# Splitting the weights of seven steps in the prologue, and the first keys in two transfers

### Which function is being tuned?

```python
# q, k, v: (4, 8, 768, 48), beta: (4, 8, 768)
k_n = k / (np.linalg.norm(k, axis=-1, keepdims=True) + 1e-06)
for t in range(S):
    kt, vt, bt = (k_n[:, :, t], v[:, :, t], beta[:, :, t, None])
    y[:, :, t] = np.einsum('bhd,bhde->bhe', q[:, :, t], state)
    v_old = np.einsum('bhde,bhd->bhe', state, kt)
    state = state + bt[:, :, :, None] * np.einsum('bhd,bhe->bhde', kt, vt - v_old)
x = y as (3072, 384)
h = x @ moe_w_in;  x = np.where(h > 0.0, h, np.exp(np.minimum(h, 0.0)) - 1.0) @ moe_w_out   # 384 -> 2048 -> 384
h = x @ moe2_w_in; y = (h * (1.0 / (1.0 + np.exp(-1.702 * h)))) @ moe2_w_out
```

### Which lines change?

The weights of steps 12 to 18 (`EARLY`) are no longer split beside steps 9 to 15 of block 0. They are loaded in the prologue into four places (two in `out_sb`, two in `k_sb`, free at that time), split there with the high part by ScalarE and the low part by GpSimd, into four places in `x_hi` and `x_lo`, and stored to DRAM. Block 0 then loads the parts of these steps from DRAM, as the later blocks do. The tokens' transfer of block 0 comes after these loads and stores. The first keys are loaded in two transfers of half the pairs each, with a semaphore each. The rings of raw weights count only the steps that are still split beside block 0.

```diff
@@ -28,7 +28,10 @@
 RAW_RING, SPLIT_RING = 4, 5
 AHEAD = 3
 LOW_BY_DVE = range(7, 25)
-LATE_LOW = {FC - 2: [], FC - 1: [FC - 2 + AHEAD, FC - 1 + AHEAD]}
+EARLY = range(12, 19)
+PLACES = 4
+SPLIT_STEPS = [s for s in range(STEPS) if s not in EARLY]
+LATE_LOW = {FC - 2: [], FC - 1: [s for s in (FC - 2 + AHEAD, FC - 1 + AHEAD) if s not in EARLY]}
 GELU_SCALE = 1.702
 
 
@@ -124,7 +127,13 @@
     outputs, states = [("yT", b) for b in ALL], [("state", n) for n in range(len(HALVES))]
 
     read = keys + [("source", (n, part)) for part in range(2) for n in range(SUBS)]
-    read += [("lanes", 0)] + [("norms", n) for n in (1, 2)] + [("lanes", 1), ("lanes", 2)] + [("values", b) for b in ALL]
+    read += [("lanes", 0)] + [("norms", n) for n in (1, 2)] + [("lanes", 1), ("lanes", 2)]
+    read += [("early_hi", 0), ("early_hi", 1)]
+    for n in range(len(EARLY)):
+        read += [("early_hi", n + 2)] * (n + 2 < len(EARLY))
+        if n % 2 == 1:
+            read += [("values", n // 2)]
+    read += [("values", b) for b in range(len(EARLY) // 2, B)]
     read += [("clear", n) for n in range(CLEARS)]
     read += [("columns", r) for r in column_groups(23)] + [("inverse", n) for n in range(2)] + [("place", n) for n in range(SUBS)]
     read += [("solve", (0, first)), ("solve", (0, second)), ("gramQ", 0)]
@@ -277,8 +286,23 @@
 
 def loads_to_ring(s, it):
 
+
     at = it * STEPS + s
-    return sum(n % SPLIT_RING == at % SPLIT_RING for n in range(STEPS, at + 1))
+    return sum(n % SPLIT_RING == at % SPLIT_RING for n in [*EARLY, *range(STEPS, at + 1)] if n <= at)
+
+
+def stored_from_ring(s):
+
+    return sum(n % SPLIT_RING == s % SPLIT_RING for n in SPLIT_STEPS if n <= s)
+
+
+def splits_before(s):
+
+    return sum(n < s for n in SPLIT_STEPS)
+
+
+def first_block_loads(s, it):
+    return isinstance(it, int) and it == 0 and s not in EARLY
 
 
 def g_user_before(s):
@@ -346,6 +370,10 @@
         g_hi = sb("g_hi", [P, G_RING, TOK], F32R)
         g_lo = sb("g_lo", [P, G_RING, TOK], F32R)
         out_sb = sb("out_sb", [P, DC, TOK])
+        early_raw = [x[:, i * 2 * HD:(i + 1) * 2 * HD].rearrange("p (m n) -> p m n", m=2)
+                     for x in (out_sb[:].rearrange("p c t -> p (c t)"), k_sb[:]) for i in range(2)]
+        early_parts = [x[:, i, :, :].rearrange("p c t -> p (c t)").rearrange("p (m w n) -> p m w n", m=2, w=2)
+                       for i in (1, 0) for x in (x_hi, x_lo)]
 
         slot = [ctx.enter_context(nc.psum_tensor(f"slot{i}", [P, 512], F32)) for i in range(BANKS)]
         h_ps = [ctx.enter_context(nc.psum_tensor(f"h_ps{i}", [P, TOK], F32)) for i in range(2)]
...
...
...
@@ -441,7 +478,9 @@
                 if it:
                     sp.wait_ge(slot_filled, filled_before(it - 1) + 1 + max(
                         n for n, x in enumerate(table(it - 1).slots) if x[0] in ("gramK", "gramQ", "resid")))
-                sp.dma_start(kq_t[:, :, 0, :], k_t[it, :, :, :]).then_inc(kt_in, 16)
+                for n, arrived in enumerate(kt_in):
+                    pairs = slice(n * PAIRS // 2, (n + 1) * PAIRS // 2)
+                    sp.dma_start(kq_t[:, pairs, 0, :], k_t[it, :, pairs, :]).then_inc(arrived, 16)
 
             def load_attention(it):
 
@@ -453,15 +492,15 @@
 
             def load_weights(s):
 
-                ring = s % RAW_RING
+                ring = splits_before(s) % RAW_RING
                 sp.dma_start(w_raw[:, ring, 0:HD], w_in[s, :, :]).then_inc(w_in_sem[ring], 16)
                 sp.dma_start(w_raw[:, ring, HD:2 * HD], w_out[s, :, :]).then_inc(w_in_sem[ring], 16)
 
             def store_parts(s):
 
                 low_done(sp, s)
-                if s + RAW_RING < STEPS:
-                    load_weights(s + RAW_RING)
+                if splits_before(s) + RAW_RING < len(SPLIT_STEPS):
+                    load_weights(SPLIT_STEPS[splits_before(s) + RAW_RING])
                 sp.dma_start(w_parts[s, :, :, :, :], w_hl[:, :, s % SPLIT_RING, :, :].bitcast(F32)).then_inc(
                     w_stored[s % SPLIT_RING], 16)
 
@@ -472,10 +511,13 @@
                     sp.wait_ge(h_ready, it * STEPS + s - SPLIT_RING + 1)
                 else:
                     sp.wait_ge(y_done, CREDIT + it * STEPS + s - SPLIT_RING + 1)
+                if it == 0:
+                    sp.wait_ge(w_stored[ring], 16 * stored_from_ring(s - SPLIT_RING))
+                    sp.wait_ge(early_stored[EARLY.index(s) % PLACES], 16 * (EARLY.index(s) // PLACES + 1))
                 if it == 1 and s < SPLIT_RING:
-                    sp.wait_ge(w_stored[ring], 16 * ((STEPS - 1 - ring) // SPLIT_RING + 1))
-                if it == 1:
-                    sp.wait_ge(w_stored[s % SPLIT_RING], 16 * (s // SPLIT_RING + 1))
+                    sp.wait_ge(w_stored[ring], 16 * stored_from_ring(max(n for n in range(STEPS) if n % SPLIT_RING == ring)))
+                if it == 1 and s not in EARLY:
+                    sp.wait_ge(w_stored[s % SPLIT_RING], 16 * stored_from_ring(s))
                 sp.dma_start(w_hl[:, which, ring, :, :].bitcast(F32), w_parts[s, :, which, :, :]).then_inc(
                     w_parts_in[which][ring], 16)
 
@@ -499,10 +541,10 @@
                         load_keys(it + 2)
                     if s == 3 and not (isinstance(it, int) and it == 0):
                         store_out(it - 1)
-                    if first and s + AHEAD < STEPS:
+                    if first and s + AHEAD in SPLIT_STEPS:
                         store_parts(s + AHEAD)
                     for which, ahead in ((0, s + SPLIT_RING), (1, s + SPLIT_RING - 2)):
-                        if not first and ahead < STEPS:
+                        if not first_block_loads(ahead, it) and ahead < STEPS:
                             load_parts(which, ahead, it)
                         elif left >= 1 and ahead >= STEPS:
                             load_parts(which, ahead - STEPS, it + 1)
@@ -512,9 +554,26 @@
             load_attention(0)
             for s in range(AHEAD, RAW_RING):
                 load_weights(s)
-            load_tokens(0)
+
+            def load_early(n):
+
+                if n >= PLACES:
+                    sp.wait_ge(early_low_ready, n - PLACES + 1)
+                raw = early_raw[n % PLACES]
+                for m, w in enumerate((w_in, w_out)):
+                    sp.dma_start(raw[:, m, :], w[EARLY[n], :, :]).then_inc(early_in[n % PLACES], 16)
+
+            for n in range(PLACES):
+                load_early(n)
             for s in range(AHEAD):
                 store_parts(s)
+            for n, s in enumerate(EARLY):
+                sp.wait_ge(early_low_ready, n + 1)
+                sp.dma_start(w_parts[s, :, :, :, :], early_parts[n % PLACES].bitcast(F32)).then_inc(early_stored[n % PLACES], 16)
+                if n + PLACES < len(EARLY):
+                    load_early(n + PLACES)
+            sp.wait_ge(early_low_ready, len(EARLY))
+            load_tokens(0)
             layers(0, 2)
             for it in range(1, BLOCKS - 2):
                 layers(it, 2)
@@ -558,20 +617,29 @@
 
             def split_low(s):
 
-                pool.wait_ge(w_hi_ready, s + 1)
+                pool.wait_ge(w_hi_ready, splits_before(s) + 1)
                 nc.gpsimd.tensor_tensor(w_hl[:, :, s % SPLIT_RING, 1, :],
-                                        w_raw[:, s % RAW_RING, :].rearrange("p (m n) -> p m n", m=2),
+                                        w_raw[:, splits_before(s) % RAW_RING, :].rearrange("p (m n) -> p m n", m=2),
                                         w_hl[:, :, s % SPLIT_RING, 0, :].bitcast(F32), ALU.subtract).then_inc(w_lo_ready_pool, 1)
 
             def layers(it, left):
                 for s in range(STEPS):
-                    if isinstance(it, int) and it == 0 and s + AHEAD < STEPS and s + AHEAD not in LOW_BY_DVE:
+                    if isinstance(it, int) and it == 0 and s + AHEAD in SPLIT_STEPS and s + AHEAD not in LOW_BY_DVE:
                         split_low(s + AHEAD)
                     if left >= 1 and s == 5:
                         roots(it + 1)
 
+            def early_low(n):
+
+                pool.wait_ge(early_hi_ready, n + 1)
+                raw, parts = early_raw[n % PLACES], early_parts[n % PLACES]
+                nc.gpsimd.tensor_tensor(parts[:, :, 1, :], raw,
+                                        parts[:, :, 0, :].bitcast(F32), ALU.subtract).then_inc(early_low_ready, 1)
+
             for s in range(AHEAD):
                 split_low(s)
+            for n in range(len(EARLY)):
+                early_low(n)
             layers(0, 2)
             for it in range(1, BLOCKS - 2):
                 layers(it, 2)
@@ -624,8 +692,18 @@
                         last = nc.scalar.copy(u_sb[SUB * r:SUB * r + SUB, b * H:(b + 1) * H, 0:D],
                                               ps[SUB * b:SUB * b + SUB, 0:HD].rearrange("p (h e) -> p h e", e=D))
                     last.then_inc(slot_read_act, 1)
+                if stage == "early_hi":
+
```

(51 more changed lines are left out.)

### Where does the old version spend its time?

The page is one execution under the profiler, slowest core; times in us unless marked ns, Lnnn a source line. Parts: engine busy times, 40 slices in busy tenths (PEclk is TensorE's granted clock), DMA queues, the critical chain, the costliest instruction groups (busy, mean ns, idle before and its releaser), DMA issues.

```text
span 1010.4 us, 23261 instructions
## 1 busy us (share of the span) xinstructions
PE 973.5 (96%) x9598; PEld 792.0 (78%) x9598; DVE 626.8 (62%) x1514; ACT 485.3 (48%) x760; POOL 60.0 (6%) x36
## 2 busy tenths in 40 slices
PE   4599998999999999999999999999999999999998
PEld 4477877787788887788878788878788878888887
DVE  6967799635687644677754578754568864433433
ACT  5346664743654533554443464363365353344432
POOL 4002200220100000020000020000020000000000
PEclk9699999999999999999999999999999999999999
DMA  9036767866675755665854777664766565576662
GB/s 318 32 89 231 261 227 252 278 232 210 209 192 168 215 158 157 216 204 143 253 152 123 249 211 193 199 173 128 243 192 192 167 172 143 146 224 194 191 198 65
DMA packets 71016, 191.93 MB, mean 190 GB/s; under 512 B 8192, under 2 KB 16384, under 8 KB 69376
## 3 DMA queue, kind: packets, MB, share of 16 engines
q1 hardware_dynamic: 70912, 190.44, 61.4%
HBM read 160.53 MB, written 29.88 MB: 188 GB/s over the span
## 4 chain that ended last, share of the span: by engine, by line
PE 89%; DVE 7%; ACT 2%; issue 2%; DMA 1%; ACTq 0%; DVEq 0%; SPq 0%
PE y_ps L1132 38%; PE h_ps L1113 37%; PE slot L1073 3%; PE slot L958 2%; PE slot L1042 2%; PE slot L1026 1%; PE y_ps L942 1%; DVE lanes L810 1%; PE slot L1052 1%; DVE inv_lane L816 1%; PE slot L961 1%; PE slot L1083 1%; ACT w_hl L643 1%; DVE w_hl L876 1%; DMA kq_t<-k_t 1%
## 5 line engine op out<-in xcount | busy, mean ns | idle before, releaser
L1132 PE MATMUL y_ps<-g_hi,w_hl 128*128 128x512 f32 x1152 | 363.9, 397 | 0.0
L1113 PE MATMUL h_ps<-x_hi,w_hl 128*128 128x512 f32 x1152 | 357.3, 394 | 5.6 <-DVE g_sb L892 3.1
L1113 PEld LDWEIGHTS h_ps<-x_hi,w_hl 128*128 128x128 f32 x1152 | 212.5, 188 | 51.4 <-issue 8.0
L1132 PEld LDWEIGHTS y_ps<-g_hi,w_hl 128*128 128x128 f32 x1152 | 210.6, 188 | 46.3 <-issue 1.3
L659 ACT CAST g_hi<-g_sb 128x512 fp32r<-128x512 f32 x192 | 119.2, 621 | 264.4 <-DVE g_sb L892 156.3
L1132 PE MATMUL y_ps<-g_lo,w_hl 128*128 128x512 f32 x576 | 224.6, 390 | 0.0
L1113 PE MATMUL h_ps<-x_lo,w_hl 128*128 128x512 f32 x576 | 221.2, 391 | 0.0
L901 DVE TENSOR_TENSOR g_lo<-g_sb,g_hi 128x512 fp32r<-128x512 f32 x192 | 132.8, 692 | 99.3 <-ACT g_hi L659 97.9
L1132 PEld LDWEIGHTS y_ps<-g_lo,w_hl 128*128 128x128 f32 x576 | 108.1, 188 | 23.5
L1113 PEld LDWEIGHTS h_ps<-x_lo,w_hl 128*128 128x128 f32 x576 | 108.2, 188 | 22.7
L892 DVE TENSOR_TENSOR g_sb<-h_ps,e_sb 128x512 f32<-128x512 f32 x96 | 66.0, 687 | 93.3 <-ACT e_sb L654 92.3
(11 more groups left out here) (127 smaller groups left out, 832.0 us busy)
## 6 DMA issues: line engine op xcount, KB each, us to landing
w_hl<-w_parts SPq DMA_DIRECT2D x320, 384.0 KB, 3.3
w_parts<-w_hl SPq DMA_DIRECT2D x32, 768.0 KB, 4.8
kq_t<-k_t SPq DMA_DIRECT2D x6, 1024.0 KB, 6.4
w_raw<-w_in SPq DMA_DIRECT2D x32, 192.0 KB, 2.5
w_raw<-w_out SPq DMA_DIRECT2D x32, 192.0 KB, 3.3
kq_t<-q_t SPq DMA_DIRECT2D x6, 1024.0 KB, 6.6
v_sb<-v_tok SPq DMA_DIRECT2D x6, 768.0 KB, 6.4
k_sb<-k_tok SPq DMA_DIRECT2D x6, 768.0 KB, 6.4
```

The costliest lines, as they stand in the source:

```text
L1113: last = nc.tensor.matmul(h_ps[s % 2][:], w_hl[:, 0, ring, w, c * P:(c + 1) * P], x[:, m, c, :], start=(c, n) == order[0], stop=(c, n) == ...
L1132: last = nc.tensor.matmul(y_ps[c][:], w_hl[:, 1, ring, w, cols], g[:, g_buffer(s), :], start=f == 0 and n == 0, stop=f == FC - 1 and n == 2)
```

### How fast was the old version?

| | |
|---|---|
| time, median of 3 runs | 1012.23 us (1011.81 to 1012.97) |
| the profiled execution's own time | 1012.18 us |
| its span in the trace | 1010.4 us |
| PE busy | 973.5 us (96%) |
| VectorE busy | 626.8 us (62%) |
| ScalarE busy | 485.3 us (48%) |
| GpSimd busy | 60.0 us (6%) |
| HBM traffic | read 160.53 MB, written 29.88 MB |
| chain that ended last | PE 89%, DVE 7%, ACT 2%, issue 2%, DMA 1% |

### Did it help?

The edit cost 0.68% of the run time.

The changed kernel takes 1019.49 us (1019.14 to 1019.68, 4 runs) against 1012.37 us (1011.81 to 1012.97, 4 runs) of the kernel before, a ratio of 1.0068 (95% interval 1.0055 to 1.008): slower by 7.1 us. The span of its profiled execution is 1018.0 us against 1010.4.

What follows compares the result with a forecast made beforehand. TensorE was taken to set the pace, except VectorE and ScalarE in block 0's eleventh to twenty-first steps and VectorE's columns ending the prologue; 1.2 + 1.6 + 0.7 + 1.0 = 4.5 us off 1012.2 gave 1007.7 us, between 1005.0 and 1010.8.

Steps and rivals of the forecast that it cites:

- GpSimd has room between 20 and 40 us, and its subtractions cost VectorE's chain of lane columns nothing in the sum: Prologue: seven low parts cost GpSimd 7 times 1.84 us, with room between 20 and 40 us; VectorE's lane columns set the end.
- The strongest way to lose: Prologue: subtractions and 8 MB of traffic cost 5 us more than block 0 gives back, 1014.5 us; slower by over 0.2%: 0.06.
- The traffic falls into a stretch where the queues are all but idle: Prologue: transfers of 2.8 MB in and 5.5 MB out meet nearly idle queues; tokens still arrive well before 72 us.
- ScalarE's copies have room: Prologue: seven early weight splits cost ScalarE 7 times 0.83 us, for which it has room between 20 and 40 us.
- The first keys give 1.0 us: Prologue: half the gram evictions come some 2 us earlier; about 1.0 us gained, as ScalarE's sources stand behind three weight splits.
- Block 0 gives back 1.2 + 1.6 + 0.7 = 3.5 us: Block 0, seven splits removed: 1.2 us from steps 10 to 15, 1.6 from 15 to 16, 0.7 in steps 16 and 17.
- The first two terms: Block 0: about 1.2 us back between g_sb of steps 10 and 15, about 1.6 us from step 15 to 16.
- the third: Block 0, steps 16 and 17: a smaller backlog gives perhaps 0.7 us.
- The rest passes it on: Rest of the kernel: bound by TensorE, it passes on the summed gain of 4.5 us.

### Why was the prediction wrong?

The forecast was 4.5 us faster; the kernel became 7.1 us slower. The main cause is GpSimd's seven subtractions in the prologue, which stop VectorE's chain of lane columns. Added alone to the kernel before they raised the time from 1012.7 to 1023.7 us (ratio 1.0113, 1.0096 to 1.013); cut to two elements in the changed kernel they let it fall from 1019.5 to 1009.8 us.

- *GpSimd has room between 20 and 40 us, and its subtractions cost VectorE's chain of lane columns nothing in the sum.* This step failed. GpSimd was idle there, but VectorE could not run its instructions with two SBUF inputs beside it. The stretch of the columns grew from 25.3 to 36.0 us, by 10.7, for seven subtractions of 1.8 us. The Trainium skill, in "SBUF — State Buffer", section "SBUF: two separate sides", says that the two engines share a pair of ports under an exclusive lock, held for a whole instruction, against VectorE instructions with two SBUF inputs or in a 2-port mode. The trace agrees: column instructions of 0.20 us took 1.5 and 1.7 and ended 0.1 us after the subtraction beside them. For all GpSimd instructions the whole length does not hold: beside a power of 5.45 us on GpSimd, VectorE's instructions with two SBUF inputs kept their durations (0.69 and 0.96 us).
- *What the rows of before could have told.* GpSimd's three low splits of the prologue (9.3 to 14.7 us) stood beside evictions, which read PSUM and kept 0.6 us each, and its eleven later ones met no VectorE instruction with two SBUF inputs either, so their durations told nothing about such company. What they did tell is that the chain ran through VectorE from 11 to 36 us, but for 0.3 us of ScalarE, so that a stop there reaches the first solve all but at once (0.8 us of slack, behind TensorE's filler products).
- *The strongest way to lose* named these subtractions slowing the columns, along with the traffic, at 5 us more than block 0 gives back, with a chance of 0.06 for a slower kernel. The time written beside it, 1014.5 us, does not follow: 5 us on 1012.2 are 1017.2. The mechanism was named and mis-sized: by the traces the prologue lost 11.1 us and block 0 gave back 3.1, a balance of 8.0. Of the 11.1, 8.8 are the later start of the first solve (56.5 instead of 47.7 us) and 2.3 are TensorE's clock, granted at 0.54 (1.2 GHz) from 55 to 60 us after 4.5 us of idle. With 30 instead of 20 filler products ahead of the first solve the clock stayed at 1.00 and the stretch from there to block 0's first product took its old 21.9 us instead of 24.2.
- *The traffic falls into a stretch where the queues are all but idle.* Right in what it cost VectorE, not in the reason. From 20 to 30 us the DMA engines of the kernel before were already busy for a share of 0.74, and with the added transfers they stayed at about 1.04 to 39 us; the fifth of the weights landed so late that GpSimd's last three subtractions came at 34.7 us and later. But with the subtractions out, and all 8 MB of loads and stores in place, the stretch of the columns took 25.28 us against 25.26. The same section of the Trainium skill says that engines and transfers have separate ports and can't slow each other; the columns' old durations at a DMA share of 1.04 agree.
- *ScalarE's copies have room.* Nearly. With the subtractions out, ScalarE, which waits for loads between its copies and its value products, placed its part of the inverse at 46.9 us instead of 45.8, and its first copies behind the solve came 0.3 us later, though VectorE's inverse was ready 0.4 earlier: some 0.7 us. In the changed kernel this lay hidden behind VectorE's delay.
- *The first keys give 1.0 us.* In the changed kernel the lanes were transposed 1.07 us earlier (16.25 instead of 17.32), which is in the 11.1 us. Alone the two transfers brought block 0's first product forward by 0.6 us and the time by a ratio of 0.9992 (0.9982 to 1.0001), not told apart from nothing. The reason given, ScalarE's sources, was not the one seen: VectorE's own four source instructions moved beside GpSimd's splits of steps 0 to 2 and took 4.0 us instead of 2.5.
- *Block 0 gives back 1.2 + 1.6 + 0.7 = 3.5 us.* Right in sum, 3.1 us; and 3.5 with the low parts made by VectorE. The first two terms, up to step 16, measured 3.2 together against 2.8, but that is luck in part: steps 10 to 15 gave 4.1 us, step 15 to 16 took 1.5 more, and 0.6 came before step 10; the third, a smaller backlog afterwards, measured nothing: steps 16 to 21 took 25.6 us in both kernels.
- *The rest passes it on.* Right: from the first yT of block 0 to the end 794.0 us against 794.3.

With the mechanism known, an estimate from rows would have been: 7 times 1.8 = 12.6 us of GpSimd at most, less what VectorE overtakes, on a chain with 0.8 us of slack, against 4.5 us of gain. That is slower, unless VectorE overtakes more than half of it.

### What carries over to other kernels?

An idle engine is not a free one: before work goes to GpSimd, look at what VectorE runs in the same microseconds, and whether both its inputs lie in SBUF. A chain of short instructions is a bad neighbour: a column of 0.20 us waited up to 1.5 us for a subtraction of 1.80. Here VectorE did the seven subtractions itself in 6.1 us, less than the 10.7 it lost by having them done for it. And a delay that leaves TensorE idle can cost twice: here 8.8 us until the first solve, with 4.5 us of idle in it, and then 2.3 us of lower clock.

### What did the runs show of the hardware that was not expected?

- The exclusion does not split the time evenly. One GpSimd subtraction stood as busy for 10.27 us, while VectorE ran its columns without a break for the first 8.5; three added ones took 14.03 us together in another run. In the first columns the two took turns. In each of four runs (the changed kernel, with more fillers, with the subtractions cut to two elements, and the subtractions alone) the one that waited got in at the same place of VectorE's chain, the pair of columns of 96 elements (about 0.2 us each) behind longer ones. Whether the length of the columns decides it was not tried.
- So GpSimd's busy time in a trace holds its waiting: 1.80 us of work was shown as 10.27 in the changed kernel, and two elements a partition as 3.82 in another run.
- Also a copy of 1024 elements with one SBUF input (0.70 to 2.20 us) and a scaling of 32 elements (0.19 to 1.67 us) were held up. The evictions from PSUM, with the mask as their second input, kept 0.6 us beside GpSimd.
- Not every GpSimd instruction holds VectorE up for its whole length. In the kernel before, a power of 128x32 elements, from SBUF to SBUF, is shown for 5.45 us, and VectorE's subtractions with two SBUF inputs keep their durations inside it:

```profile
108.39 5.45 POOL L557 TENSOR_TENSOR norm<-n,half_power 128x32 f32<-128x32 f32 x1 [14.26 <-DVE n L715]
```

```profile
109.60 0.69 DVE L901 TENSOR_TENSOR g_lo<-g_sb,g_hi 128x512 fp32r<-128x512 f32 x1 [0.69 <-ACT g_hi L659]
110.34 0.96 DVE L876 TENSOR_TENSOR w_hl<-w_raw,w_hl 128x768 fp32r<-128x768 f32 x1
```
